# Gram products of the first pair on four array parts, transposes and fillers ahead of them, and the first loads of x shared anew

## The chip, the cores and the metric

The kernel runs on one core of one Trainium2 chip. The metric is the device time of one execution in microseconds (us). TensorE is written PE, VectorE DVE, ScalarE ACT, GpSimd POOL, SyncE SP; SP mostly issues DMAs.

## The reference

A gated delta-rule attention is followed by two feed-forward blocks. Shapes: q, k, v are 4 x 8 x 768 x 48, beta 4 x 8 x 768, all float32.

```
k_n = k / (norm(k, axis=-1) + 1e-06)
state = zeros((B, H, D, D))
for t in range(S):
    y[:, :, t] = q_t @ state
    v_old = state^T k_n_t
    state = state + beta_t * outer(k_n_t, v_t - v_old)
x = y.transpose(0, 2, 1, 3).reshape(3072, 384)
x = ((x @ w_a) * (x @ w_b)) @ w_out              # d_ff 1536
h = x @ w_in                                     # d_ff 2048
out = (max(h, 0) + alpha * min(h, 0)) @ w_out2
```

## The kernel before

**Stages.** The 768 tokens are 12 chunks of 64, taken as 6 pairs. There are 32 sequences (4 batches x 8 heads), held as 16 units of two heads. A unit's two heads lie on partitions 0 to 47 and 64 to 111; units 0 to 7 are half 0, units 8 to 15 half 1, and half 1 keeps its two heads on swapped output partitions. For one pair the kernel transposes k and q, forms gram products of k with k and of k with q, inverts a unit-triangular 64 x 64 matrix per sequence and chunk by a chain of DVE products and sums (the solver, L1000 to L1065), and then runs the two chunks' state recurrence (steps H1, H2, H3, H4, HS, HY). Its result y goes by SBUF-to-SBUF DMAs into `x_raw` (384 features x 512 tokens), is split into a high and a low part (`x_hi` by ACT, `x_lo` by DVE), and feeds the feed-forward units A, BB, O, H, Y of that tile of 512 tokens. Each feed-forward product is three matmuls (high by high, low by high, high by low), L508 to L510. The attention work of pair i+1 is laid between the feed-forward units of tile i. Only pair 0 has nothing beside it.

**What sets the order.** One list, `seq`, is written by hand; every engine walks it and takes the steps that are its own. So the place of a step in `seq` is its place in that engine's queue. Ring buffers and semaphores do the rest.

**Pair 0, up to the solver.** The steps, in the order of the list before:
- `("LTK", 0, b)`, `("LTQ", 0, b)`: loads of k and q with tokens on partitions, one DMA for each batch b. SP issues them, but for k's batch 3, which ACT issues. The q loads wait until the last transposes of k (`TRK` 3) are in PSUM.
- `("F", n)`: a filler, one bf16 matmul of constants (L636), 128x512, into bank n. Nothing reads it.
- `("KS0", b)`: on DVE the squares of k of batch b and their sum (L1073, L1075).
- `("TRK", b)`, `("TRQ", b)`: on PE four transposes of k or q (L547); the copy out of PSUM is ACT's (L858 to L864), but DVE's for `TRK` 3 (L1080).
- `("BP", 0)`: beta of pair 0 is transposed by 12 small matmuls (L599); `("BP", 1)` does the same for all other pairs.
- `("KP",)`: 16 small matmuls move the sums to where they are needed (L555, L557), half of them with `swapped`, an identity with its 32-blocks exchanged, made by DVE at L988.
- `("KN", 0)`: ACT takes their root (L832). `("KI", 0)`: DVE adds 1e-6, inverts, and scales beta (L1094 to L1102).
- `("GK", c, hf)`: the gram products of chunk c and half hf, 32 matmuls 48x64 by 48x64 each (L570). Half 0 uses the array parts (rows 0 to 47, columns 0 to 63) and (rows 64 to 111, columns 64 to 127); half 1 the two crossed parts.
- `("GE", c, hf)`: DVE scales that bank by beta into `gs` (L1154).
- `("DG0", hf)`: the diagonal 32 x 32 blocks of both chunks of half hf go to `dgc`. ACT copies quadrants 0 and 1 (L871, 32x256 each). Quadrants 2 and 3 (`other_blocks`, L402) are POOL's for half 0 and DVE's for half 1.
- `("IN", 0)`: DVE transposes `dgc` into `blk` (L1007), the solver's first step. It waits for all three engines' blocks.

**After it.** PE transposes q, forms the products of k and q (`GQ`, L582: all four parts in turn), `BP` 1, and the transposes and gram products of pair 1 (`TR` L537, `GG` L625) while DVE solves. Then POOL scales v (L1311), and H2 (L672) begins. Fillers stand between the recurrence's steps. The first `F` in bank 0 waits until ACT has copied the last gram products of pair 1 (`sp_free`, L896).

**x of pair 0.** `x_parts()` yields ten pieces of y (heads cut at multiples of 128 features); `x_rows` issues a slice of them. For the second half of the tokens SP takes pieces 0, 3, 6, 9, ACT 1, 4, 7 and POOL 2, 5, 8. Pieces 0 to 2 are features 0 to 127 (kc 0), 3 to 6 kc 1, 7 to 9 kc 2.

## Time and profile before

| what | value |
|---|---|
| runs before | 1041.05, 1044.13, 1044.09 us; median 1044.09 us |
| profiled execution | 1043.06 us, of it 1041.3 us span |
| PE busy | 1015.5 us, 98% of the span |
| DVE, ACT, POOL busy | 55%, 39%, 12% |
| solver of pair 0 begins (`IN`) | 20.05 us |
| first feed-forward matmul | 79.39 us |

Times in rows are us from the span's start. A row "idle before <-releaser" gives how long the engine stood before the instruction and what ended that. PEclk is the clock granted to PE, 1.00 for 2.4 GHz and 0.50 for 1.2 GHz. In the first 22 us of this trace the column reads 1.00 although the matmuls last as long as they do where it reads 0.50, so for that stretch the durations are what counts.

### The profile page before, as it was taken

What the parts mean: (1) busy time and instruction counts of PE and PEld (TensorE: products, weight loads), DVE (VectorE), ACT (ScalarE), POOL (GpSimd) and SP (SyncE); (2) the same over time, 40 slices, a digit from 0 to 9 for tenths busy, and PEclk for the clock granted to TensorE, in tenths of its full rate; (3) what the DMA queues carried; (4) which work ended last, traced back from release to release, by engine and by line L of the source; (5) the groups of instructions that cost most, each with busy time, mean ns of one, the idle gap of its engine ahead of it and who ended that gap; (6) DMA issues with size and microseconds to landing.
All of it is one profiled execution on the core that took longest, in us unless ns stands there. A gap on an engine that the chain in (4) does not pass through costs nothing.

```text
span 1041.3 us, 23976 instructions
## 1 busy us (share of the span) xinstructions
PE 1015.5 (98%) x10049; PEld 854.4 (82%) x10049; DVE 573.2 (55%) x891; ACT 405.9 (39%) x772; POOL 121.3 (12%) x126
## 2 busy tenths in 40 slices
PE   7779999999999999999999999999999999999998
PEld 6557888898888888787889788889888888888898
DVE  6967866554686343486444477544368633322433
ACT  3516445564314344413444422435431333321433
POOL 4324663450000010000001000001000000000000
PEclk9799999999999999999999999999999999999999
DMA  8827998787985566786557596556556445766662
GB/s 117 170 61 246 314 322 276 244 273 240 233 225 165 164 187 195 198 243 182 148 154 248 152 257 194 157 169 199 181 169 195 153 140 184 232 194 194 184 191 80
DMA packets 191738, 203.80 MB, mean 196 GB/s; under 512 B 109232, under 2 KB 139168, under 8 KB 191632
## 3 DMA queue, kind: packets, MB, share of 16 engines
q1 hardware_dynamic: 189040, 200.92, 65.5%
q8 instruction: 81, 1.33, 0.6%
q0 software_dynamic: 896, 1.01, 0.5%
q10 hardware_dynamic: 1696, 0.34, 0.2%
q14 instruction: 25, 0.20, 0.1%
HBM read 166.04 MB, written 31.46 MB: 190 GB/s over the span
## 4 chain that ended last, share of the span: by engine, by line
PE 93%; DVE 4%; issue 1%; ACT 1%; DMA 1%; POOL 0%; SPq 0%; DVEq 0%; ACTq 0%; POOLq 0%
PE bank L508 28%; PE bank L510 27%; PE bank L509 27%; PE bank L625 2%; PE bank L728 1%; PE bank L647 1%; PE bank L672 1%; PE bank L678 1%; PE bank L675 1%; PE bank L693 1%; PE bank L537 1%; PE bank L570 1%; PE bank L722 1%; PE bank L725 1%; DMA k_tok<-in_k_dram 1%
## 5 line engine op out<-in xcount | busy, mean ns | idle before, releaser
L961 ACT CAST g_hi<-g_sb 128x512 fp32r<-128x512 f32 x168 | 104.2, 620 | 246.1 <-DVE g_sb L1242 154.8
L508 PE MATMUL bank<-x_hi,w_two 128*128 128x512 f32 x432 | 171.5, 397 | 1.0 <-DVE x_lo L1231 1.0
L1247 DVE SCALAR_TENSOR_TENSOR g_sb<-f_sb,neg_alpha,e_sb 128x512 f32<-128x512 f32 x96 | 73.7, 768 | 177.5 <-ACT f_sb L958 176.9
L509 PE MATMUL bank<-x_lo,w_two 128*128 128x512 f32 x432 | 168.7, 391 | 0.0
L510 PE MATMUL bank<-x_hi,w_two 128*128 128x512 f32 x432 | 168.7, 391 | 0.0
L1253 DVE TENSOR_TENSOR g_lo<-g_sb,g_hi 128x512 fp32r<-128x512 f32 x168 | 121.1, 721 | 79.4 <-ACT g_hi L961 79.1
L510 PE MATMUL bank<-w_two,g_lo 128*128 128x384 f32 x384 | 129.5, 337 | 0.0
L508 PE MATMUL bank<-w_two,g_hi 128*128 128x384 f32 x384 | 129.4, 337 | 0.0
L509 PE MATMUL bank<-w_two,g_hi 128*128 128x384 f32 x384 | 129.0, 336 | 0.0
L1242 DVE TENSOR_TENSOR g_sb<-e_sb,bank 128x512 f32<-128x512 f32 x72 | 49.5, 687 | 136.0 <-PE bank L510 135.6
L508 PE MATMUL bank<-m_hi,w_two 128*128 128x512 f32 x288 | 118.2, 411 | 0.1
L510 PE MATMUL bank<-m_hi,w_two 128*128 128x512 f32 x288 | 113.5, 394 | 0.0
L509 PE MATMUL bank<-m_lo,w_two 128*128 128x512 f32 x288 | 113.4, 394 | 0.0
L957 ACT ACTIVATE e_sb<-bank 128x512 f32<-128x512 f32 x96 | 57.3, 596 | 132.6 <-PE bank L510 132.6
L950 ACT COPY e_sb<-bank 128x512 f32<-128x512 f32 x72 | 42.3, 587 | 143.1 <-PE bank L510 143.0
L508 PEld LDWEIGHTS bank<-x_hi,w_two 128*128 128x128 f32 x432 | 81.2, 188 | 19.5 <-issue 2.8
L510 PEld LDWEIGHTS bank<-x_hi,w_two 128*128 128x128 f32 x432 | 81.2, 188 | 17.1
L509 PEld LDWEIGHTS bank<-x_lo,w_two 128*128 128x128 f32 x432 | 81.2, 188 | 15.7
L1321 POOL TENSOR_TENSOR w_two<-w_ring,w_two 128x384 fp32r<-128x384 f32 x68 | 79.4, 1181 | 95.6 <-ACT w_two L936 95.5
L508 PE MATMUL bank<-g_hi,w_two 128*128 128x512 f32 x216 | 85.8, 397 | 0.3 <-DVE g_lo L1253 0.3
L509 PE MATMUL bank<-g_lo,w_two 128*128 128x512 f32 x216 | 84.4, 391 | 0.0
L510 PE MATMUL bank<-g_hi,w_two 128*128 128x512 f32 x216 | 84.3, 390 | 0.0
(153 smaller groups left out, 1543.0 us busy)
## 6 DMA issues: line engine op xcount, KB each, us to landing
w_two<-split_scratch SPq DMA_DIRECT2D x340, 384.0 KB, 3.5
split_scratch<-w_two SPq DMA_DIRECT2D x68, 384.0 KB, 4.5
w_ring<-in_moe_w_out_dram SPq DMA_DIRECT2D x28, 192.0 KB, 4.5
q_tok<-in_q_dram SPq DMA_DIRECT2D x24, 192.0 KB, 4.8
out_dram<-o_sb SPq DMA_DIRECT2D x24, 192.0 KB, 3.6
k_tok<-in_k_dram SPq DMA_DIRECT2D x23, 192.0 KB, 4.7
w_ring<-in_moe_w_in_dram SPq DMA_DIRECT2D x16, 192.0 KB, 4.2
x_raw<-y_sb SPq DMA_DIRECT2D x30, 96.0 KB, 2.4
```

Source lines behind the costliest of these rows:

```text
L508: pe.matmul(dst, lhs_hi, rhs_hi, start=start, stop=False)
L509: pe.matmul(dst, lhs_hi, rhs_lo, start=False, stop=False)
L510: return pe.matmul(dst, lhs_lo, rhs_hi, start=False, stop=stop)
L537: mm = pe.transpose(bk[:, j, i], src[:, 2 * g + j].rearrange("p h t -> p (h t)"), ident[:])
L625: mm = pe.matmul(bk[hf][tok(hf, h), 2 * T * j:2 * T * (j + 1)].rearrange("p (i t) -> p i t", t=T), kt(p, hf, w, e, rows), both, start=True ...
L950: act.copy(e_sb[:, f % 2], h_bank[0][:, :]).then_inc(e_ok, 1)
L957: act.activation(e_sb[:, f % 2], h_bank[f % 2][:, :], ACT.Relu).then_inc(e_ok, 1)
L961: act.copy(g_hi[:, j % GR], g_sb[:, j % GR]).then_inc(gh_ok, 1)
L1242: dve.tensor_tensor(g_sb[:, j % GR], e_sb[:, f % 2], h_bank[1][:, :], ALU.mult).then_inc(g_ok, 1)
L1247: dve.scalar_tensor_tensor(g_sb[:, j % GR], f_sb[:, f % 2], neg_alpha[:, f:f + 1], e_sb[:, f % 2], ALU.mult, ALU.add).then_inc(g_ok, 1)
L1253: dve.tensor_tensor(g_lo[:, s], g_sb[:, s], g_hi[:, s].bitcast(F32), ALU.subtract).then_inc(gl_ok, 1)
L1321: pool.tensor_tensor(w_lo[:, r], w_raw[:, r], w_hi[:, r].bitcast(F32), ALU.subtract).then_inc(lo_ok, 1)
```

## The change

- `GK` now takes a chunk, `("GK", c)`, and does both halves in turn, so that successive matmuls go to all four array parts. It waits for the copies of all four `TRK`, and chunk 1 for the root too.
- All `TRK`, `BP` 0 and `KP` stand ahead of the first `GK`. There are 12 fillers among them (3 before).
- ACT copies `TRK` 3 out; the DVE copy is gone. `swapped` is made by POOL, ahead of its other constants, not by DVE.
- `GE` runs chunk by chunk, `DG0` too. ACT still copies quadrants 0 and 1 (eight copies of 32x256). Of quadrants 2 and 3 POOL takes chunk 0 and DVE chunk 1, two copies of 32x512 each.
- `BP` 1 stands between `TRQ` 1 and `TRQ` 2, ahead of `GQ`.
- Second-half pieces of x: SP 0, 3, 7; ACT 1, 4, 9; POOL 2, 5, 6, 8.

```
-        seq += [("F", 3)] * 3 + [("KS0", 0), ("KS0", 1), ("TRK", 0), ("TRK", 1), ("TRK", 2), ("BP", 0), ("GK", 0, 0)]
-        seq += [("KS0", 2), ("KS0", 3), ("TRK", 3), ("KP",), ("KN", 0), ("KI", 0), ("GK", 1, 0), ("GK", 0, 1), ("GK", 1, 1)]
-        seq += [("GE", 0, 0), ("GE", 1, 0), ("DG0", 0), ("GE", 0, 1), ("GE", 1, 1), ("DG0", 1), ("IN", 0)]
+        seq += [("F", 3)] * 5 + [("KS0", 0), ("KS0", 1), ("TRK", 0)] + [("F", 3)] * 3 + [("TRK", 1)] + [("F", 3)] * 2
+        seq += [("KS0", 2), ("KS0", 3), ("TRK", 2), ("TRK", 3), ("BP", 0), ("F", 3), ("F", 3), ("KP",), ("KN", 0), ("KI", 0)]
+        seq += [("GK", 0), ("GK", 1)]
+        seq += [("GE", 0, 0), ("GE", 0, 1), ("DG0", 0), ("GE", 1, 0), ("GE", 1, 1), ("DG0", 1), ("IN", 0)]
...
-        seq += [("TRQ", b) for b in range(B)] + [("GQ", 0), ("GQ", 1), ("GC",), ("BP", 1)]
+        seq += [("TRQ", 0), ("TRQ", 1), ("BP", 1), ("TRQ", 2), ("TRQ", 3), ("GQ", 0), ("GQ", 1), ("GC",)]
...
+        X_SP, X_ACT, X_POOL = (0, 3, 7), (1, 4, 9), (2, 5, 6, 8)
...
-        def other_blocks(engine, hf):
+        def other_blocks(engine, c):
             for i in (2, 3):
-                for c in range(2):
-                    ins = engine.tensor_copy(dgc[quad(i), c * U + UH * hf:c * U + UH * hf + UH, :],
-                                             gs(c)[quad(i), units(hf), SB * (i - 2):SB * (i - 2) + SB])
+                ins = engine.tensor_copy(dgc[quad(i), c * U:c * U + U, :], gs(c)[quad(i), :, SB * (i - 2):SB * (i - 2) + SB])
...
                     for j in range(UH):
-                        for h, rows in enumerate(LOW):
-                            mm = pe.matmul(g0_bank[2 * c + hf][tok(hf, h), T * j:T * (j + 1)], kt(0, hf, j, c, rows),
-                                           kt(0, hf, j, c, rows), start=True, stop=True)
+                        for hf in range(2):
+                            for h, rows in enumerate(LOW):
+                                mm = pe.matmul(g0_bank[2 * c + hf][tok(hf, h), T * j:T * (j + 1)], kt(0, hf, j, c, rows),
+                                               kt(0, hf, j, c, rows), start=True, stop=True)
...
                 elif kind == "DG0":
-                    hf = st[1]
-                    for c in range(2):
-                        act.wait_ge(gk_free, 2 * hf + c + 1)
+                    c = st[1]
+                    for hf in range(2):
+                        act.wait_ge(gk_free, 2 * c + hf + 1)
```

The order on PE from its first matmul, before (L599 is `BP` 0, L555 and L557 are `KP`, L570 is `GK`):

```order
L636 MATMUL bank<-warm 128x512 x3
L547 MATMUL bank<-ident,k_tok 128x128 x12
L599 MATMUL bank<-ident,y_sb 64x2x8 x2
L599 MATMUL bank<-ident,y_sb 32x2x8 x4
L570 MATMUL bank<-kq 64x64 x16
L547 MATMUL bank<-ident,k_tok 128x128 x4
L555 MATMUL bank<-ksum_tok,ident 64x8
L557 MATMUL bank<-ksum_tok,swapped 64x8
```

After it come the other `KP` matmuls and the other three parts of `GK`. Now the same stretch reads:

```order
L636 MATMUL bank<-warm 128x512 x5
L547 MATMUL bank<-ident,k_tok 128x128 x4
L636 MATMUL bank<-warm 128x512 x3
L547 MATMUL bank<-ident,k_tok 128x128 x4
L636 MATMUL bank<-warm 128x512 x2
L547 MATMUL bank<-ident,k_tok 128x128 x8
L599 MATMUL bank<-ident,y_sb 64x2x8 x2
L599 MATMUL bank<-ident,y_sb 32x2x8 x4
L636 MATMUL bank<-warm 128x512 x2
L555 MATMUL bank<-ksum_tok,ident 64x8
L557 MATMUL bank<-ksum_tok,swapped 64x8
```

The first quarter of `GK` has moved behind all transposes and `KP`, and nine fillers stand among the transposes. DVE's queue from the sums of batch 3 to the solver's first step, before (L1154 is `GE`, L402 the blocks):

```order
L1075 TENSOR_REDUCE ksum_tok<-w_sb 128x8
L1080 COPY kz<-bank 128x8x32 x2
L1094 TENSOR_SCALAR knorm<-knorm 128x32
L1097 RECIPROCAL kinv<-knorm 128x32
L1100 TENSOR_TENSOR beta_all<-beta_all,kinv 128x32
L1102 TENSOR_TENSOR beta_all<-beta_all,kinv 128x32
L1154 TENSOR_TENSOR gs_0<-bank,beta_all 128x512
L1154 TENSOR_TENSOR gs_1<-bank,beta_all 128x512
L1154 TENSOR_TENSOR gs_0<-bank,beta_all 128x512
L1154 TENSOR_TENSOR gs_1<-bank,beta_all 128x512
```

And now (the new file's line numbers):

```order
L1069 TENSOR_REDUCE ksum_tok<-w_sb 128x8
L1082 TENSOR_SCALAR knorm<-knorm 128x32
L1085 RECIPROCAL kinv<-knorm 128x32
L1088 TENSOR_TENSOR beta_all<-beta_all,kinv 128x32
L1090 TENSOR_TENSOR beta_all<-beta_all,kinv 128x32
L1142 TENSOR_TENSOR gs_0<-bank,beta_all 128x512 x2
L1142 TENSOR_TENSOR gs_1<-bank,beta_all 128x512 x2
L403 COPY dgc<-gs_1 32x512 x2
L1001 STREAM_TRANSPOSE blk<-dgc 128x1024
```

The copy of `TRK` 3 is gone from it, the two chunks no longer alternate, and the four block copies have become two. ACT's queue in the same stretch, before:

```order
L858 COPY kq<-bank 128x8x64 x2
L860 COPY kz<-bank 128x8x64
L823 COPY beta_all<-bank 128x32
L832 ACTIVATE knorm<-bank 128x32
L871 COPY dgc<-gs_0 32x256 x2
L871 COPY dgc<-gs_1 32x256 x2
L871 COPY dgc<-gs_0 32x256 x2
L871 COPY dgc<-gs_1 32x256 x2
```

And now:

```order
L858 COPY kq<-bank 128x8x64 x2
L860 COPY kz<-bank 128x8x64 x2
L823 COPY beta_all<-bank 128x32
L832 ACTIVATE knorm<-bank 128x32
L871 COPY dgc<-gs_0 32x256 x4
L871 COPY dgc<-gs_1 32x256 x4
```

ACT has one more copy of transposes ahead of the root, and its block copies take chunk 0 first, then chunk 1.

## Rows read from the trace of the kernel before

**Rows 1.** The page: busy time of PE to POOL, and the chain's shares by engine.

```profile
PE 1015.5 (98%) x10049; PEld 854.4 (82%) x10049; DVE 573.2 (55%) x891; ACT 405.9 (39%) x772; POOL 121.3 (12%) x126
...
PE 93%; DVE 4%; issue 1%; ACT 1%; DMA 1%; POOL 0%; SPq 0%; DVEq 0%; ACTq 0%; POOLq 0%
```

**Rows 2.** Chain that ended last, 0 to 90 us: start, duration, what.

```profile
13.12 4.98 PE bank L570 x96
...
20.05 1.97 DVE blk L1007
...
47.40 1.49 POOL r_sb L1311
...
49.47 1.50 PE bank L672 x64
50.98 1.39 PE bank L636 x3
...
65.14 0.76 PE bank L636 x3
...
74.64 3.17 DMA x_raw<-y_sb
...
79.39 0.47 PE bank L508
```

**Rows 3.** Timeline of PE, 0 to 75 us: start, duration, operation, idle before.

```profile
2.60 1.46 PE L636 MATMUL bank<-warm 128*128 128x512 bf16 x3 [2.60 <-DVE inv L984]
...
6.69 1.97 PE L547 MATMUL bank<-ident,k_tok 128*128 128x128 f32 x8 [0.89 <-DMA k_tok<-in_k_dram]
...
24.25 0.25 PE L582 MATMUL bank<-kq 48*64 48x64 f32 x2
...
25.18 0.30 PE L582 MATMUL bank<-kq 48*64 48x64 f32 x2
...
25.43 0.38 PE L582 MATMUL bank<-kq 48*64 48x64 f32 x2
...
26.60 0.38 PE L582 MATMUL bank<-kq 48*64 48x64 f32 x2
...
29.34 0.29 PE L599 MATMUL bank<-ident,y_sb 32*32 32x16 f32 x4 [1.01 <-issue]
...
47.08 1.04 PE L636 MATMUL bank<-warm 128*128 128x512 bf16 x4 [1.93 <-ACT kz L896]
```

**Rows 4.** Source line L547: durations min/median/max in ns, first and last start.

```profile
L547 PE MATMUL bank<-ident,q_tok x16: 274/418/472, 18.0 to 21.9; 128*128 128x128 f32 x16
```

**Rows 5.** Windows of 1 us: length, busy by engine, then PEclk, DMA share, GB/s.

```profile
24.00:25.00 1.00, 0.83 (x56) 0.86 (x60) 0.90 (x4) 0.00 (x0) 0.00 (x0) 1.00 1.44 161
...
26.00:27.00 1.00, 1.00 (x41) 0.88 (x35) 1.00 (x2) 0.00 (x0) 1.00 (x3) 0.50 1.47 177
```

**Rows 6.** Timeline of DVE, 0 to 75 us.

```profile
3.08 1.98 DVE L988 COPY swapped<-ident 128x64 f32<-128x64 f32 x2 [0.47 <-POOL ident L1273]
...
9.30 0.55 DVE L1075 TENSOR_REDUCE ksum_tok<-w_sb 128x8 f32<-128x384 f32 x1
...
14.61 1.29 DVE L1154 TENSOR_TENSOR gs<-bank,beta_all 128x512 f32<-128x512 f32 x2
...
18.85 0.99 DVE L402 COPY dgc<-gs 32x256 f32<-32x256 f32 x4
```

**Rows 7.** Timeline of ACT, 0 to 75 us.

```profile
13.18 0.20 ACT L832 ACTIVATE knorm<-bank 128x32 f32<-128x32 f32 x1 [3.71 <-PE bank L557]
15.33 1.65 ACT L871 COPY dgc<-gs 32x256 f32<-32x256 f32 x4 [1.96 <-DVE gs L1154]
```

**Rows 8.** Timeline of POOL, 0 to 75 us.

```profile
7.05 5.02 POOL L411 DMA_DIRECT2D y_sb<-in_beta_dram  x10 [0.30 <-POOL upper L1286]
15.96 1.52 POOL L402 COPY dgc<-gs 32x256 f32<-32x256 f32 x4 [3.89 <-DVE gs L1154]
```

**Rows 9.** Timeline of ACT, 70 to 90 us.

```profile
78.92 1.33 ACT L943 CAST x_hi<-x_raw 128x512 fp32r<-128x512 f32 x2 [0.40 <-DMA x_raw<-y_sb]
```

More of the change, by code:

```diff
@@ L383, in build @@
         NX = len(list(x_parts()))
-        XP = [[sum(1 for n, x in enumerate(x_parts()) if x[2] == kc and (n % 3 == 2) == gp) for kc in range(KC)] for gp in range(2)]
+        X_SP, X_ACT, X_POOL = (0, 3, 7), (1, 4, 9), (2, 5, 6, 8)
+        XP = [[sum(1 for n, x in enumerate(x_parts()) if x[2] == kc and (n in X_POOL) == gp) for kc in range(KC)] for gp in range(2)]
         def x_rows(queue, p, lo, hi, some, loaded):
             yv = y_sb[:].rearrange("p (b u) s -> p b u s", b=B)
-            for h, e, kc, row, n in list(x_parts())[some]:
+            for h, e, kc, row, n in [list(x_parts())[m] for m in some]:
                 queue.dma_start(x_raw[row:row + n, kc].rearrange("p (b s) -> p b s", b=B)[:, :, lo:hi],
@@ L851, in _ @@
                         ins.then_inc(free[g % 2], 1)
-                elif kind in ("TRK", "TRQ") and st != ("TRK", 3):
+                elif kind in ("TRK", "TRQ"):
                     g = st[1]
@@ L1075, in _ @@
                     dve.tensor_reduce(ksum_tok[:, UQ * b:UQ * b + UQ], squares0(b), AX.X, ALU.add).then_inc(ks0_ok, 1)
-                elif kind == "TRK" and st[1] == 3:
-                    dve.wait_ge(*is_full(1, *st))
-                    src = att[1][:, :].rearrange("p (w e t) -> p w e t", e=2, t=T)
-                    for i in range(2):
-                        ins = dve.tensor_copy(kz0[:, UQ:UH, :, 0, SB * i:SB * i + SB], src[:, :, :, SB * (1 - i):SB * (1 - i) + SB])
-                    ins.then_inc(free[1], 1)
                 elif kind == "KS":
```

34 lines of the change are left out of this document (16 added, 18 removed).

## The prediction

> **What bounds the kernel now.** I read the page first: PE is busy for 98% of the span and carries 93% of the chain that ended last [rows 1]. Then the chain over the first 90 us. There it is not PE that bounds. From the gram products at 13.12 the chain goes to DVE's `blk` at 20.05, stays with the solver on DVE until POOL scales v at 47.40, goes through the recurrence (H2 at 49.47) to the loads of x at 74.64, and reaches the first feed-forward matmul at 79.39 [rows 2]. Everything the change touches lies ahead of 79.39, and after it PE runs the same instructions back to back. So the change is worth what it moves 79.39, through two places: the start of the solver (`IN`, 20.05), and the loads of x. From 20.05 to 47.40 DVE has 27.35 us of dependent work that the change leaves alone; a start that is earlier by some time is handed on whole, if nothing else is late at H2.
>
> **What clock the gram products had.** GQ is already written over four array parts. Its starts go from 24.25 to 25.18 in 16 groups of four (58 ns a group) where the granted clock reads 1.00, and from 25.43 to 26.60 in 11 groups (106 ns) where it reads 0.50 [rows 3, 5]. GK, two parts at a time, took 4.98 us for 96 matmuls, 104 ns a pair [rows 2]: the lower level, 1.2 GHz. The transposes of q say the same, with 418 ns in the middle and 274 at best, the short ones at their end, near 21.9 [rows 4]. So all of GK ran at the lower level, and PE rose after about 3.9 us of transposes of q, from 18.0 on.
>
> **The change, part by part.**
>
> 1. When `KP` can start. It needs the sums of all four batches; DVE ends the last at 9.30 + 0.55 = 9.85 [rows 6]. That stays: the sums wait for k's loads, and PE too waited for them until 6.69 [rows 3]. So the removed `swapped` copies (1.98 us on DVE, ended before that [rows 6]) give nothing there. On PE the new order has 12 fillers, 16 transposes and `BP` 0 ahead of `KP`. At the lower level, 12 x 0.42 (three in 1.46, the last one's tail off), 16 x 0.24 (eight in 1.97) and some 0.5 for `BP` make 9.4 us from 2.60, so PE is there at 12.0. But this is 9 us of dense work without a gap, and the rows above show PE rise after about 3.9 us of such. Rising between 6.4 and 9.4, the rest takes half the time: PE arrives between 9.2 and 10.7. I take `KP` at 10.0, its 16 matmuls and the hand-over as 0.8, and the root at 10.8, against 13.18 before [rows 7]. That the DVE copy of `TRK` 3 goes, and ACT has one more, is hidden: both would be done by 10.3, ahead of the root.
>
> 2. Root to first `GE`. 14.61 - 13.18 = 1.43 before [rows 6, 7], four small DVE operations, unchanged. It holds if GK's chunk 0 is ready, 16 groups x 58 ns = 0.9 us at the higher level: it is. First `GE` at 12.2. At the lower level it is 16 x 106 ns = 1.7 us plus a hand-over, 0.3 later than the root allows.
>
> 3. `GE` to `IN`. Before, GE 3 and 4 had to wait for GK, and `IN` came 20.05 - 14.61 = 5.44 us after the first GE. Now GK is done 1.0 us after chunk 0, so four GE run in 4 x 0.65 = 2.6 us, then DVE's block copies. Before they were four of 256 elements in 0.99 [rows 6]; two of 512 cost between 0.5 and 1.0, and end at 3.6 at most. ACT has eight copies of 0.41, beginning 15.33 - 14.61 = 0.72 after the first GE [rows 6, 7]: 0.72 + 3.3 = 4.0. POOL has 1.52 us of copies from 1.4 on: 2.9 [rows 8]. ACT is last, and with 0.2 for the hand-over `IN` comes 4.2 after the first GE: at 16.4. Gain 3.65 us, bounds 3.0 (PE at `KP` by 10.7) and 4.1 (`KP` in 0.5 and a little on each copy).
>
> 4. What is late next. H2 needs the fillers that wait for ACT's last gram copies: four of them from 47.08, 1.04 us, so PE was free at 48.12 and H2 began at 49.47 [rows 2, 3], a slack of 1.35. With a gain of 3.65 that other chain must move by 2.3. It starts where GK ends (18.10 before, 12.7 now, 5.4 earlier) and at the q loads, which wait for `TRK` 3 (about 12 before, 9.4 now, 2.6 earlier). `BP` 1, with its issue gap of 1.01 us [rows 3], leaves the place between GQ and the transposes of pair 1 and goes where PE waits for q and for ACT anyway. I get 4.5 earlier. It costs nothing here, and it is a rival below.
>
> 5. x. ACT's second cast waited 0.40 us for its DMA [rows 9]. SP's third piece (kc 1) goes to POOL, SP's fourth (kc 2) to ACT. For kc 0, on which 79.39 rests, nothing moves: SP, ACT and POOL each issue one of its pieces first, as before. At most 0.40 goes from the second cast, of which the first x_lo and PE's own three matmuls of kc 0 hide half. I take 0.2 us, bounds 0 and 0.4.
>
> 6. The other moves have one answer, nothing: SP's later loads go as early as they did or earlier, and no feed-forward instruction changes.
>
> Sum: 3.65 + 0.2 = 3.85. The profiled execution took 1043.06, 1.03 below the median of the three runs; of those four values the middle is 1043.6. From it I forecast 1043.6 - 3.85 = 1039.7 (1039.2 from the profiled execution itself).
>
> **A rule that speaks against it.** The DVE copies of `swapped` began at 3.08 and took 1.98 us for 2 x 64 elements a partition, while four copies of 256 took 0.99 [rows 6]: something held them. The Trainium skill (SBUF — State Buffer, Who interferes with whom) says that DVE copies in its fast two-port mode and GpSimd share a port pair, and the one that starts first keeps it for its whole instruction. That agrees with the long row. By that rule the DVE block copies, now beside POOL's, would wait until POOL ends (2.9 after the first GE) and end at 3.9, still ahead of ACT's 4.0; the sum stays unless POOL is late.
>
> **The rivals.**
> - *POOL is late.* Its ten loads of beta ended at 12.07 [rows 8] and now stand behind the two `swapped` copies. If each costs the 1.98 that the pair cost on DVE, the loads end at 16.0, the blocks at 17.5, and `IN` at 17.7: the gain falls by 1.3, to 1041.0. It decides once the shift passes 14.8 - 12.1 = 2.7 us. For it: no row has such a copy on POOL. Against: POOL's own 256-element copies take 0.38 each [rows 8]. An issue gap of 1.0 us inside the fast burst of GK costs about the same [rows 3].
> - *The clock stays low.* PE waits between fillers, or rises only after GK. Then PE is at `KP` at 12.0, the root at 13.1, the first GE at 14.9, GK ends at 16.5, the fourth GE near 18.0, and copies bring `IN` to 19.2. Gain 0.8 + 0.2: 1042.6. For it: 22 us of this trace at the low level. Against: the transposes of q.
> - *The other chain sets H2.* If the transposes and grams of pair 1 move by 0 instead of 4.5 (late q loads, DMAs crowding each other), the gain is the slack, 1.35: 1042.3. It decides below 2.3.
> - *Slower: the recurrence runs at the low level.* PE now idles 2 us, not 1.35, between the fillers and H2, and may then stay low through the steps after it. Three fillers took 1.39 us at 50.98 and 0.76 at 65.14 [rows 2]; the low stretch there cost about 1 us in 3.4. It turns the gain around if 13 us more of the 30 us from 49.47 to 79.39 run low. With 20 us more, 1043.6 - 3.85 + 5.9 = 1045.6. Against: fillers stand at every step, and only one such stretch occurs before.
> - *The order does not take four parts at once.* GQ's pace excludes it, so it has no chance of its own.
>
> **How the numbers follow.** Forecast case 0.55 (1038.5 to 1040.6); POOL late or an issue gap 0.15 (1041.0); clock low 0.20 (1042.6); other chain 0.06 (1042.3); slower 0.04 (1045.6). The range 1037.5 to 1043.3 takes all but the last and some scatter of the runs, which was 3 us before. About 0.3%, 3.1 us, is what a measurement of this kernel can tell from no change. The forecast case clears that bound only in part (1043.6 - 3.1 = 1040.5): faster 0.50, same 0.46, slower 0.04.
>
> **What would show it.** `blk` at 16.4; GK as 64 matmuls in 0.9 us a chunk, at 58 ns a group; the root at 10.8; ACT's last block copy ending just before `blk`; H2 at 45.8 with PE's fillers done before; the first L508 at 75.5. Wrong would be: groups of 106 ns, a DVE wait for POOL ahead of `blk`, PE's H2 fillers ending after the solver, or H2 to L508 longer than 29.9 us.

## The result and the profile after

Thirteen runs of each kernel, taken in turn, gave these times:

| | before | after |
|---|---|---|
| median | 1041.29 us | 1036.97 us |
| lowest, highest | 1040.72, 1044.13 us | 1035.64, 1041.84 us |
| ratio, 95% interval | | 0.9958, 0.9944 to 0.9973 |

The change is faster by 0.42% or 4.3 us at the medians. The forecast was 3.85 us faster, to 1039.7, with 1037.5 to 1043.3 as the range. The size of the gain is about right, but the time lies half a microsecond below the range. The times of the kernel before fall on two levels: of its 13 runs 8 lie between 1040.7 and 1041.6, and 5 between 1043.8 and 1044.1. Three of the four executions from which the forecast took its base of 1043.6 were on the upper one.

The page after shows PE at 98% as in [rows 1]. In the first 90 us of its chain `DMA y_sb<-in_beta_dram` is new and stands ahead of all PE lines.

```profile
PE 1011.7 (98%) x10058; PEld 849.0 (82%) x10058; DVE 570.5 (55%) x885; ACT 406.1 (39%) x773; POOL 122.8 (12%) x127
...
by line: issue 7.9%; DMA y_sb<-in_beta_dram 6.1%; PE bank L508 5.8%; PE bank L510 5.3%; PE bank L509 5.3%; POOL y_sb L411 5.0%; PE bank L537 4.7%; PE bank L582 4.5%; PE bank L636 3.9%; DMA x_raw<-y_sb 3.5%; PE bank L625 3.3%; ACT kz L850 2.
```

PE's timeline, to set beside [rows 3] (start, duration, operation, idle before). L555 is the first matmul of `KP`. The gram products run from 10.54 to 12.7 in groups of four matmuls. 10.64 is the second group and 11.46 the last of chunk 0, so a group takes 58 ns; 12.49 is the last of all 32.

```profile
2.60 2.31 PE L636 MATMUL bank<-warm 128*128 128x512 bf16 x5 [2.60 <-DVE inv L984]
...
7.94 1.13 PE L547 MATMUL bank<-ident,k_tok 128*128 128x128 f32 x8
...
9.97 0.22 PE L555 MATMUL bank<-ksum_tok,ident 128*64 128x8 f32 x1
...
10.54 0.27 PE L570 MATMUL bank<-kq 48*64 48x64 f32 x2
...
10.64 0.23 PE L570 MATMUL bank<-kq 48*64 48x64 f32 x2
...
11.46 0.23 PE L570 MATMUL bank<-kq 48*64 48x64 f32 x2
...
12.49 0.25 PE L570 MATMUL bank<-kq 48*64 48x64 f32 x2
...
17.78 1.42 PE L599 MATMUL bank<-ident,y_sb 128*64 128x64 f32 x24 [3.25 <-DMA y_sb<-in_beta_dram]
...
44.81 1.89 PE L636 MATMUL bank<-warm 128*128 128x512 bf16 x4 [1.75 <-ACT kz L896]
46.63 1.50 PE L672 MATMUL bank<-r_sb,xt 32*32 32x48 f32 x64
```

DVE, ACT and POOL, to set beside [rows 6 to 8]:

```profile
12.09 2.48 DVE L1142 TENSOR_TENSOR gs<-bank,beta_all 128x512 f32<-128x512 f32 x4
14.61 0.85 DVE L403 COPY dgc<-gs 32x512 f32<-32x512 f32 x2
16.23 1.92 DVE L1001 STREAM_TRANSPOSE blk<-dgc 128x1024 f32<-128x1024 f32 x1 [0.76 <-ACT dgc L871]
```

```profile
10.66 0.20 ACT L832 ACTIVATE knorm<-bank 128x32 f32<-128x32 f32 x1 [0.88 <-PE bank L557]
12.82 3.32 ACT L871 COPY dgc<-gs 32x256 f32<-32x256 f32 x8 [1.96 <-DVE gs L1142]
```

```profile
3.43 0.41 POOL L1265 COPY swapped<-ident 128x64 f32<-128x64 f32 x2
...
7.63 5.03 POOL L411 DMA_DIRECT2D y_sb<-in_beta_dram  x10 [0.30 <-POOL upper L1278]
13.45 1.26 POOL L403 COPY dgc<-gs 32x512 f32<-32x512 f32 x2 [0.79 <-DVE gs L1142]
```

So the solver starts at 16.23 instead of 20.05, 3.82 us earlier. The first feed-forward matmul comes at 73.38 instead of 79.39, 6.0 us earlier, and the profiled executions differ by 1043.06 - 1037.62 = 5.4 us. Three milestones show where the parts lie:

| us from the span's start | before | after | earlier by |
|---|---|---|---|
| solver starts (`blk`) | 20.05 | 16.23 | 3.82 |
| H2 of chunk 0 | 49.47 | 46.63 | 2.84 |
| first L508 | 79.39 | 73.38 | 6.01 |

In this profile about 1 us of the solver's gain is lost by H2, and 3.2 us more are won between H2 and the first L508, where the change touches no instruction but the three loads of x. The first is not a fixed property of the kernel after: in its two later profiles (after_again, after_third) H2 came at 45.89 and 45.92.

The time from H2 on is where the two profiles differ most. The chain of waits in HY of chunk 0 (L728, 32 matmuls) and in H4 of chunk 1 (L678), first of before. "issue" is time in which PE waited for nothing that the profile shows.

```profile
59.22 0.69 PE bank L728 x18
59.91 1.12 issue
61.02 0.61 PE bank L728 x14
...
68.02 0.58 PE bank L678 x31
68.60 0.68 issue
69.29 0.54 PE bank L678 x28
```

And the same two steps after:

```profile
55.36 1.03 PE bank L728 x32
...
62.61 1.08 PE bank L678 x56
```

In before PE stood in the middle of each step, 1.12 and 0.68 us, and these gaps are gone. What PE seems to have lacked in them is instructions. The DMA queue of kind "instruction" brings them in packets of 1.33 MB / 81 = 16 KB. In before, PE waited for DVE at the step HS (L693) until 57.63 and no such packet came in that time. One came after the wait, and PE ran dry at 59.91. This is the DMA view of before for 55.5 to 57.6 us, then for 57.6 to 60 us:

```profile
DMA packets 0, 0.00 MB, mean 0 GB/s; under 512 B 0, under 2 KB 0, under 8 KB 0
```

```profile
DMA packets 1, 0.02 MB, mean 7 GB/s; under 512 B 0, under 2 KB 0, under 8 KB 0
...
q8 instruction: 1, 0.02, 3.0%
```

In after, the packet came while PE waited at that same step (51.5 to 53.7 us):

```profile
DMA packets 1, 0.02 MB, mean 7 GB/s; under 512 B 0, under 2 KB 0, under 8 KB 0
...
q8 instruction: 1, 0.02, 2.7%
```

No other DMA ran in these stretches, so no other traffic of the core delayed the packet. What differs is its place: the nine added fillers (each a load of weights and a matmul) move all later instructions of PE 18 places on. The suspicion is that the instruction at which a new packet is asked for then lies ahead of the wait at HS instead of behind it.

### The profile page after: what moved, and what is told of

Its sections match the earlier page's. It is cut to its first block, busy times and chain, and to the rows that moved or that the text cites. A ratio compares the mean times of both kernels' runs of the same rounds, so it can differ in the third digit from the quotient of the medians.

```text
span 1035.9 us, 23990 instructions
## 1 busy us (share of the span) xinstructions
PE 1011.7 (98%) x10058; PEld 849.0 (82%) x10058; DVE 570.5 (55%) x885; ACT 406.1 (39%) x773; POOL 122.8 (12%) x127
## 3 DMA queue, kind: packets, MB, share of 16 engines
q8 instruction: 81, 1.33, 0.6%
## 4 chain that ended last, share of the span: by engine, by line
PE 94%; ACT 2%; issue 1%; DVE 1%; POOL 1%; DMA 1%; SPq 0%; DVEq 0%; ACTq 0%; POOLq 0%
PE bank L508 28%; PE bank L510 27%; PE bank L509 27%; PE bank L625 2%; PE bank L537 1%; PE bank L728 1%; PE bank L647 1%; PE bank L672 1%; PE bank L678 1%; PE bank L675 1%; PE bank L693 1%; ACT kz L850 1%; PE bank L722 1%; PE bank L725 1%; DMA y_sb<-in_beta_dram 1%
## 5 line engine op out<-in xcount | busy, mean ns | idle before, releaser
L508 PE MATMUL bank<-x_hi,w_two 128*128 128x512 f32 x432 | 171.4, 397 | 1.0 <-DVE x_lo L1218 1.0
L508 PE MATMUL bank<-w_two,g_hi 128*128 128x384 f32 x384 | 129.2, 336 | 0.0
L508 PE MATMUL bank<-m_hi,w_two 128*128 128x512 f32 x288 | 118.1, 410 | 0.1
L508 PEld LDWEIGHTS bank<-x_hi,w_two 128*128 128x128 f32 x432 | 81.1, 188 | 19.7 <-issue 2.6
L508 PE MATMUL bank<-g_hi,w_two 128*128 128x512 f32 x216 | 85.8, 397 | 0.3 <-DVE g_lo L1240 0.3
```

Of the source, the lines that this page charges most:

```text
L508: pe.matmul(dst, lhs_hi, rhs_hi, start=start, stop=False)
```

## The experiments

Levels differ between chips by up to about 1 us, so each kernel is read against what ran beside it. The last column counts the executions on the upper level: over 1039.5 us for the kernels built on after, over 1042.5 us for before and shift9. One execution of after_third (2533.56 us) is left out.

| kernel | group | runs | median us | upper level |
|---|---|---|---|---|
| nofill | 1 | 12 | 1041.65 | 10 |
| bp1_late | 1 | 11 | 1037.96 | 1 |
| shift9 (on before) | 1 | 12 | 1041.38 | 1 |
| before beside group 1 | 1 | 28 | 1042.70 | 14 |
| nofill_shift9 | 2 | 12 | 1038.62 | 4 |
| twoparts | 2 | 5 | 1037.74 | 0 |
| beta_early | 2 | 6 | 1037.76 | 0 |
| bp1_late_f4 | 2 | 6 | 1037.20 | 0 |
| before beside group 2 | 2 | 17 | 1043.57 | 9 |
| after_again | 3 | 8 | 1038.08 | 3 |
| after_places | 3 | 12 | 1040.77 | 9 |
| x_old | 3 | 12 | 1037.74 | 2 |
| beta_early_f2 | 3 | 12 | 1037.51 | 3 |
| before beside group 3 | 3 | 31 | 1041.47 | 13 |
| after_third | 4 | 11 | 1037.52 | 2 |
| nofill_shift9_b | 4 | 6 | 1038.06 | 0 |
| pool_blocks | 4 | 12 | 1038.89 | 4 |
| best | 4 | 6 | 1036.97 | 0 |
| before beside group 4 | 4 | 23 | 1041.29 | 7 |

Over all groups the kernel before ran 112 times. 48 of these lie above 1042.5 us with a median of 1044.1, the other 64 have a median of 1041.2. The kernel after ran 32 times: 8 lie above 1039.5, the other 24 have a median of 1037.1.

Each kernel has one profile. In the table, "gap in HY" is the time in which PE waited for nothing that the profile shows inside HY of chunk 0, "ff" is the first feed-forward matmul, and all but the second column are us from the span's start.

| kernel | time | gap in HY | solver | H2 | HS | ff | HS to ff |
|---|---|---|---|---|---|---|---|
| before | 1043.06 | 1.12 | 20.05 | 49.47 | 57.63 | 79.39 | 21.8 |
| before_again | 1045.83 | 1.10 | 20.32 | 49.73 | 57.44 | 81.26 | 23.8 |
| shift9 | 1041.34 | none | 19.78 | 49.19 | 57.56 | 76.96 | 19.4 |
| nofill | 1043.73 | 1.39 | 17.54 | 46.94 | 55.04 | 78.35 | 23.3 |
| nofill_shift9 | 1042.05 | 1.16 | 16.65 | 46.04 | 54.18 | 77.67 | 23.5 |
| nofill_shift9_b | 1037.68 | none | 17.42 | 46.86 | 54.82 | 73.64 | 18.8 |
| after | 1037.62 | none | 16.23 | 46.63 | 53.77 | 73.38 | 19.6 |
| after_again | 1037.19 | none | 16.49 | 45.89 | 54.05 | 73.08 | 19.0 |
| after_third | 1036.87 | none | 16.55 | 45.92 | 53.75 | 72.58 | 18.8 |
| after_places | 1041.78 | 1.12 | 16.46 | 46.86 | 54.93 | 77.88 | 23.0 |
| x_old | 1040.21 | 1.61 | 16.25 | 46.60 | 53.92 | 75.58 | 21.7 |
| twoparts | 1037.87 | none | 16.84 | 46.23 | 54.19 | 73.80 | 19.6 |
| bp1_late | 1037.92 | none | 16.44 | 45.84 | 54.47 | 73.93 | 19.5 |
| bp1_late_f4 | 1036.69 | none | 16.32 | 46.85 | 53.73 | 72.55 | 18.8 |
| beta_early | 1035.78 | none | 16.45 | 45.84 | 52.81 | 71.62 | 18.8 |
| beta_early_f2 | 1037.70 | none | 16.35 | 45.81 | 54.10 | 73.65 | 19.6 |
| pool_blocks | 1036.90 | none | 16.24 | 46.55 | 53.70 | 72.91 | 19.2 |
| best | 1036.65 | none | 16.15 | 45.60 | 53.89 | 72.69 | 18.8 |

So the level of an execution can be read from its profile. The six with a gap in HY are on the upper level and take 21.7 to 23.8 us from HS to the first feed-forward matmul. The other twelve are on the lower level and take 18.8 to 19.6.

**before_again.** No edit.

> The kernel before, once more, for a second profile. In its first profile the chain from H2 (49.47 us) to the first feed-forward matmul (79.39 us) took 29.9 us, with two stretches in it in which PE had no instruction (1.27 us inside HY of chunk 0, near 60 us, and 0.82 us inside H4 of chunk 1, near 69 us); after the change the same chain took 26.6 to 27 us without them. If these gaps belong to the program (theory A: the place of the instructions in PE's stream), they stand at the same matmuls again and the chain takes 29 to 30 us. If they are chance of an execution (theory B: when a fetch of instructions meets the DMA traffic, or the phase of the clock), they are elsewhere or gone, and the chain takes 27 to 30 us. The solver begins at 20.0 +- 0.2 in both.

This one execution took 1045.83 us. The solver started at 20.32, so 0.1 later than the expectation's band. H2 to the first L508 took 31.5 us, longer than the 29 to 30 that theory A had, but the gaps stood at the same matmuls, after 18 of the 32 L728 and in L678, the latter 1.23 us long. That speaks for theory A.

**shift9.** The kernel before, with the places moved and nothing else:

```
+        seq += [("N",)] * 9
         for g in range(2):
             for c in (2, 3):
                 seq += [("GG", c, g)]
...
+                elif kind == "N":
+                    pe.matmul(bank[2][:, 0:8], warm[:, 0:P], warm[:, 0:8], start=True, stop=True)
```

> The kernel before with nine matmuls of 8 columns (constants, bank 2, never read) ahead of the first GG, where PE waits some 0.9 us for ACT anyway. It moves all later PE instructions by 18 places, as the nine added fillers of the change do, and nothing else. Theory A (the place of the instructions in PE's stream decides the gaps in the recurrence): the gaps of 1.27 and 0.82 us move or go, the time falls by 1 to 3 us. Theory B (chance of an execution, or the clock): same time as before within 0.5 us, and both levels of before's times, near 1041 and near 1044, are seen again.

Both gaps are gone. The chain of waits of shift9 (its L731 is L728 of before, its L681 is L678):

```profile
59.15 1.03 PE bank L731 x32
...
66.42 1.03 PE bank L681 x61
```

And the packet came while PE waited at HS, as in after. Eleven of the 12 runs lie between 1040.6 and 1041.8, one at 1045.5, while 14 of the 28 runs of before beside it lie above 1042.5. The median falls by 1.3 us, from 1042.70 to 1041.38. With half of the runs of before on each level, that median falls between the levels, so the counts say more: 1 of 12 against 14 of 28. So the places are a cause, and what they change is how often the upper level occurs. The lower level stays where it was (1041.3 in before of this group).

**nofill.** The kernel after with the early fillers of before:

```
-        seq += [("F", 3)] * 5 + [("KS0", 0), ("KS0", 1), ("TRK", 0)] + [("F", 3)] * 3 + [("TRK", 1)] + [("F", 3)] * 2
-        seq += [("KS0", 2), ("KS0", 3), ("TRK", 2), ("TRK", 3), ("BP", 0), ("F", 3), ("F", 3), ("KP",), ("KN", 0), ("KI", 0)]
+        seq += [("F", 3)] * 3 + [("KS0", 0), ("KS0", 1), ("TRK", 0)] + [("TRK", 1)]
+        seq += [("KS0", 2), ("KS0", 3), ("TRK", 2), ("TRK", 3), ("BP", 0), ("KP",), ("KN", 0), ("KI", 0)]
```

> The kernel after with only the 3 fillers of before at the start; the 9 fillers among the transposes and ahead of KP are gone. Theory 1 (the fillers raise the clock ahead of KP and GK): GK goes at 106 ns a group, PE still reaches KP by 10 us because 5 us of fillers are gone too, GK ends near 14.5 instead of 12.7, and the solver starts 0.8 to 1.6 us later than 16.23, at 17.0 to 17.8; time 0.8 to 1.6 us above the kernel after. Rival (four parts and the order do it all, fillers are idle work): the solver starts at 16.2 to 16.5, same time as after.

The solver started at 17.54, inside theory 1's 17.0 to 17.8: GK went at 106 ns a group, and the root came at 11.43 instead of 10.66. Theory 1 holds for the start and misses the time, which is not 0.8 to 1.6 but some 4 us above after (which ran in other groups). The stream lacks the 18 places, and the profile has both gaps again (1.39 us in L728, 0.99 in L678). Ten of 12 runs are on the upper level; the two others, 1037.2 and 1038.8, show the lower one.

**nofill_shift9 and nofill_shift9_b.** nofill with the nine tiny matmuls of shift9, the second time beside after.

> The kernel after without its 9 added fillers, but with nine matmuls of 8 columns (constants, bank 2, never read) ahead of the first GG: the early clock of nofill with the instruction places of after. In the profiles of before (two) and of nofill PE stood without instructions inside HY of chunk 0 (1.25 to 1.54 us) and inside H4 of chunk 1 (0.8 to 1.4 us); in those of after, bp1_late and shift9, whose streams are 18 places longer there, it did not. Theory A (places in the stream decide these gaps): no gap over 0.5 us between H2 and the first feed-forward matmul, and nearly all runs at nofill's lower level, 1037 to 1039 us; the nine fillers are then worth 1.3 us or so through the clock and some 2 to 3 us through the places. Theory B (the gaps are chance, or come with the early clock): runs as in nofill, most near 1041.6.

> The kernel after without its nine added fillers but with nine tiny matmuls later on, a second time, now beside the kernel after on one chip. Whatever the difference to after_third is, it is the fillers' early clock alone, since the places in the recurrence are the same. Theory 1: GK or part of it at 106 ns a group, solver's start 16.6 to 17.6 instead of 16.3, median 0.4 to 1.5 us above after_third. Rival (the fillers are worth nothing but their places): median within 0.3 us.

With nine tiny matmuls the median of nofill falls from 1041.65 to 1038.62, with 8 of 12 runs at the lower level. That is theory A, but not its "nearly all": the profiled execution itself was on the upper level (1042.05), with a gap of 1.16 us in HY and a granted clock of 0.50 from 56 to 60 us. So places set the odds, not every execution.

The solver's starts disagree too. In nofill_shift9 it was 16.65, because GK ran at 58 ns a group without the nine fillers. These are the second and the last group of chunk 0:

```profile
11.06 0.22 PE L571 MATMUL bank<-kq 48*64 48x64 f32 x2
...
11.88 0.23 PE L571 MATMUL bank<-kq 48*64 48x64 f32 x2
```

In nofill_shift9_b GK ran at 106 ns a group, and the solver started at 17.42, against 16.55 in after_third beside it. The instructions up to there are the same in both. So without the fillers GK had the low clock in two profiles of three (nofill is the other), and with them in none of the twelve profiles. Where the low clock was avoided, that was worth 0.9 us at the solver's start. The medians beside each other are 1038.06 and 1037.52, a difference of 0.5 us with a scatter as large as that, so what of it reaches the end is not settled.

**after_again and after_third.** No edit.

> The kernel after, once more, on the chip of this group, as the base for the three beside it. Solver's start 16.2 to 16.5 us, no gap over 0.5 us inside HY or H4, times mostly 1036 to 1038.

> The kernel after, a third time, as the base of this group. Solver's start 16.2 to 16.5 us; most runs 1036.5 to 1038.3.

The solver started at 16.49 and 16.55, H2 to the first L508 took 27.2 and 26.7 us, and neither profile has a gap in HY or H4. The medians are 1038.08 and 1037.52, against 1036.97 on the first chip: that is the scatter between groups.

These two profiles change a reading of the first. PE again stood for beta at `BP` 1 (3.02 and 2.33 us), but the fillers ahead of H2 had ended by the time the solver's chain was ready, and H2 came 29.4 us after the solver's start, as in before. In after's first profile it came 30.4 us after it. HS came at 53.77, 54.05 and 53.75 in the three, so this difference at H2 did not reach HS. The earlier H2 ran at a lower clock: from 48 to 50 us the granted clock was 0.56 and 0.72 in the later two, and 0.94 in after.

**after_places.** The places of after moved on until they stand to the packets as in before. 119 matmuls with their weight loads are 238 places; with the 18 of the fillers that makes 256, which fills one packet of 16 KB if an instruction has 64 bytes:

```
-        seq += [("TRQ", 0), ("TRQ", 1), ("BP", 1), ("TRQ", 2), ("TRQ", 3), ("GQ", 0), ("GQ", 1), ("GC",)]
+        seq += [("TRQ", 0), ("TRQ", 1)] + [("N",)] * 119 + [("BP", 1), ("TRQ", 2), ("TRQ", 3), ("GQ", 0), ("GQ", 1), ("GC",)]
```

> The kernel after with 119 matmuls of 8 columns (constants, never read) ahead of BP 1, where PE waits 3.3 us for beta anyway. They move all later PE instructions by 238 places; with the 18 of the nine fillers (9 load and matmul pairs) that is 256 in all against before, the size in instructions of one fetch of 16384 bytes at 64 bytes each, so the recurrence's instructions meet the fetches where they met them in before. Theory A (places decide the gaps in the recurrence): PE again stands 1.2 to 1.5 us inside HY of chunk 0 and 0.8 to 1.4 us inside H4 of chunk 1; at least half of the runs are 2 to 4 us above after_again. Theory B (the gaps do not depend on places): no such gaps, time within 0.7 us of after_again, solver's start unchanged at 16.2 to 16.5 in both theories.

The gaps are back at the very matmuls. The chain of waits of after_places (its L730 is L728, its L680 is L678):

```profile
56.52 0.69 PE bank L730 x18
57.21 1.12 issue
58.33 0.65 PE bank L730 x14
...
65.84 0.54 PE bank L680 x32
66.38 1.27 issue
67.65 0.54 PE bank L680 x29
```

Between 52.8 and 54.9 us, while PE waited at HS, no DMA packet came; the one packet came after it:

```profile
DMA packets 1, 0.02 MB, mean 7 GB/s; under 512 B 0, under 2 KB 0, under 8 KB 0
...
q8 instruction: 1, 0.02, 3.1%
```

The solver started at 16.46 as in after_again (16.49). Nine of 12 runs are above 1039.5, and the median is 2.7 us above after_again. Theory A is borne out in both directions: shift9 takes the gaps out of before's profile and most runs off its upper level, after_places puts them into after's (9 of 12 runs on the upper level, against 8 of 32 of after over all groups). The two profiles with a gap in spite of after's places are told below x_old.

**twoparts.** The loops over half and unit exchanged, so that two array parts work at a time:

```
-                    for j in range(UH):
-                        for hf in range(2):
+                    for hf in range(2):
+                        for j in range(UH):
```

> The kernel after with GK doing half 0, then half 1 of a chunk, so only two array parts work at a time; order, waits and fillers as after. Theory 1 (four parts are worth their pace): 32 pairs of 58 ns or so a chunk, GK from 10.5 to 14.3 instead of 12.7, the solver starts 0.4 to 1.2 us later than 16.23, and so does the end. Rival (ACT's eight block copies set the solver's start anyway): within 0.3 us of after.

GK ran until 14.2, as forecast, instead of 12.7. The solver started at 16.84, only 0.3 to 0.6 later than in the three profiles of after; 0.2 of the 0.6 was a later root (10.87). So theory 1's 0.4 to 1.2 is met at its lower end or missed. The median is 1037.74 with no after in its group. It is 0.8 above after's first median, but within what chips differ by.

**bp1_late and bp1_late_f4.** BP 1 behind GQ; the second, by the last two lines alone, has four more fillers ahead of H2.

```
-        seq += [("TRQ", 0), ("TRQ", 1), ("BP", 1), ("TRQ", 2), ("TRQ", 3), ("GQ", 0), ("GQ", 1), ("GC",)]
+        seq += [("TRQ", b) for b in range(B)] + [("GQ", 0), ("GQ", 1), ("GC",), ("BP", 1)]
...
-        seq += [("XT", 0)] + [("F", 0, R16 + 14)] * 3 + [("F", 0, ROWS)]
+        seq += [("XT", 0)] + [("F", 0, R16 + 14)] * 3 + [("F", 0, ROWS)] * 5
```

> The kernel after with BP 1 behind GQ, as before the change. In the profile of after, PE stood 3.25 us at BP 1 for the loads of beta (17.78 us), and the chain that ended last went over that wait, the transposes, the grams of pair 1 and four fillers to H2 at 46.70, while the solver was ready near 45.5. Theory 1 (this wait is on the path): H2 0.8 to 1.3 us earlier, time 0.8 to 1.3 us below after. Rival (the q loads and ACT's copies set that chain, BP 1's own 2.5 us come back behind GQ): within 0.4 us of after.

> bp1_late with four more fillers right ahead of H2, where its PE idled 1.45 us and then ran H2, H3 and their fillers at the lower clock (H2 to HS 8.63 us, against 7.14 in after's profile). Theory C (what PE does in the 2 us ahead of H2 decides the clock of the recurrence's first steps): the clock is up by H3, H2 to HS in 7.2 to 7.8 us, time 0.5 to 1.5 us below bp1_late. Rival (phase of the clock): same as bp1_late within 0.5 us, or later by up to 0.8 us where the eight fillers themselves run at the lower clock and end after the solver.

In bp1_late H2 came at 45.84, 0.8 earlier than in after's first profile, as theory 1 had it (but no earlier than the 45.89 and 45.92 of the later two), and the time is not below after's. H2 to HS took 8.63 us instead of 7.14. In this profile PE stood 1.45 us ahead of H2 and ran H2, H3 and the fillers at the lower level: three fillers 1.39 us as in [rows 2] at 50.98. In after the four fillers ahead of H2 ran late and slowly (1.89 us), but without a gap, and the next three took 0.90. bp1_late_f4 has H2 at 46.85 and H2 to HS in 6.88 us, less than forecast, and a median of 1037.20, which is 0.8 below bp1_late but in another group. Its eight fillers made H2 a microsecond later, and the faster steps behind it gave that back: HS came at 53.73, against 54.47 in bp1_late and 53.77 in after.

The other profiles say the same, with one exception. Fourteen have no gap between H2 and HS. In three of them the fillers ended just at H2 (after, pool_blocks, bp1_late_f4), and H2 to HS took 6.88 to 7.15 us. In ten PE had idled 0.4 to 1.7 us in between, and it took 7.71 to 8.63. The exception is beta_early: 0.59 us of idling, and 6.97.

**beta_early and beta_early_f2.** The loads of beta right behind `swapped`; the second with two more fillers ahead of H2.

```
             ins.then_inc(sw_ok, 1)
+            load_beta(pool, 2, C, b1_ld)
             pool.memset(upper[:], 1.0).then_inc(gz, 1)
...
-        seq += [("XT", 0)] + [("F", 0, R16 + 14)] * 3 + [("F", 0, ROWS)]
+        seq += [("XT", 0)] + [("F", 0, R16 + 14)] * 3 + [("F", 0, ROWS)] * 3
```

The last two lines are beta_early_f2's alone; the load that stood behind the masks goes.

> The kernel after with POOL's ten loads of beta issued right behind its two copies of swapped, at 3.8 us instead of 7.6 us, ahead of the masks. Theory 1 (the late beta is what set H2 in after's profile): BP 1 no longer waits 3.3 us, GQ starts 2 us earlier, H2 is set by the solver at 45.5 instead of 46.6; time 0 to 1 us below after. Rival 1 (bp1_late has shown it: H2 earlier by 0.8 us, but PE then idles ahead of H2, runs it at the lower clock and gives it back): H2 earlier, H2 to the first feed-forward matmul longer, time within 0.5 us of after. Rival 2 (the loads of beta crowd k's loads at 3 to 6 us): KP and the solver's start later than 16.23 by more than 0.3 us.

> beta_early with two more fillers ahead of H2. Theory C (PE kept busy ahead of H2 brings the higher clock to H2 and H3): H2 at 45.5 to 46.3 us, H2 to the first feed-forward matmul 25.5 to 27 us, time 0.5 to 1.5 us below after_again, as beta_early's own profile (71.6 us for the first feed-forward matmul, 1035.8 us) had it by chance. Rival (phase of the clock decides, fillers only shift it): median within 0.5 us of after_again.

BP 1 no longer waits for beta, and H2 is set by the solver at 45.84 and 45.81, as in the two later profiles of after (45.89, 45.92) with the wait. So the wait cost nothing that can be told apart there. beta_early's profile has the shortest H2 to L508 but one, 25.8 us, and 1035.78 us, against rival 1's forecast that this stretch would be longer; its median is 1037.76 all the same, in a group without after. beta_early_f2 took 27.8 us there, not the 25.5 to 27 forecast, and its median is 0.6 below after_again with 3 of 12 runs at the upper level. That is just inside theory C's 0.5 to 1.5, though the stretch that was to give it came out longer. The difference is within the scatter, and neither theory is shown.

**x_old.** The pieces of x shared as before.

> The kernel after with the pieces of x shared as before (SP 0, 3, 6, 9; ACT 1, 4, 7; POOL 2, 5, 8). The prediction gave the new sharing 0.2 us, bounds 0 to 0.4. In after's profile the first feed-forward product was not faster for it: the third cast waited 0.61 us for its DMA, and the third group of matmuls started 2.0 us after the first, against 1.7 in before. Theory 1 (0.2 us gained): 0.2 us above after_again, which scatter hides. Theory 2 (POOL's fourth piece is late): same or up to 0.4 us below after_again; the third group of matmuls starts at most 1.8 us after the first.

```
-        X_SP, X_ACT, X_POOL = (0, 3, 7), (1, 4, 9), (2, 5, 6, 8)
+        X_SP, X_ACT, X_POOL = (0, 3, 6, 9), (1, 4, 7), (2, 5, 8)
```

Median 0.3 below after_again, less than the scatter: the new sharing is worth nothing that can be measured. The profile of x_old was taken on the upper level (gap in HY 1.61 us), so its third group is no witness. The timeline of ACT after shows what the new sharing did to the casts; it stands beside [rows 9]:

```profile
72.78 0.62 ACT L943 CAST x_hi<-x_raw 128x512 fp32r<-128x512 f32 x1 [0.27 <-DMA x_raw<-y_sb]
74.01 0.62 ACT L943 CAST x_hi<-x_raw 128x512 fp32r<-128x512 f32 x1 [0.61 <-DMA x_raw<-y_sb]
```

The second cast waits 0.27 instead of 0.40, and the third, which did not wait before, now waits 0.61. after_again has 0.28 and 0.68.

x_old's profile bears on the places as well. Up to the first feed-forward matmul it has PE's instructions in the places of after, and still PE stood in HY, this time after 9 of the 32 matmuls and not after 18:

```profile
55.51 0.41 PE bank L728 x9
55.92 1.61 issue
57.53 1.15 PE bank L728 x23
```

Here too no packet came while PE waited at HS; this is the DMA view of x_old for 51.9 to 53.9 us:

```profile
DMA packets 0, 0.00 MB, mean 0 GB/s; under 512 B 0, under 2 KB 0, under 8 KB 0
```

nofill_shift9 shows the same, also after 9 of the 32. The link between the gap and the packet holds in all 18 profiles: in the six with a gap in HY no packet came in the 1.85 us ahead of HS, and in the twelve without one exactly one did. But the suspicion that a fixed instruction asks for the packet is not enough, since here the same instructions met it differently. What else decides it is open.

**pool_blocks and best.** POOL does ACT's last two block copies; best is beta_early_f2 with that.

```
+                        if c and hf:
+                            continue
                         act.wait_ge(gk_free, 2 * c + hf + 1)
...
+            pool.wait_ge(gk_free, 4)
+            for i in range(2):
+                ins = pool.tensor_copy(dgc[quad(i), U + UH:2 * U, :], gs(1)[quad(i), units(1), SB * i:SB * i + SB])
```

> The kernel after with ACT's last two block copies (quadrants 0 and 1 of chunk 1, half 1) done by POOL, which ended at 14.7 us while ACT ended at 16.1 and DVE waited 0.76 us for ACT. Theory 1 (ACT's eight copies set the solver's start, as the prediction had it): the solver starts 0.5 to 0.8 us earlier, at 15.4 to 15.8. H2 in after's profile was set by ACT's gram copies and the fillers, not by the solver, so: theory 1a (slack is used up, the other chain sets H2) time as after_third within 0.3 us; theory 1b (the other chain begins with ACT's copies of q, which also come 0.8 us earlier) time 0.4 to 0.8 us below. Rival: POOL and DVE hold each other up, start no earlier than 16.2.

> beta_early_f2 with the block copies of pool_blocks: beta early, two more fillers ahead of H2, POOL takes two of ACT's copies. Solver's start 15.4 to 15.8, H2 at 45.0 to 45.6, as both chains come earlier. Theory 1 (both chains are handed on whole): median 0.7 to 1.5 us below after_third. Rival (clock phase and gaps scatter more than that): median within 0.5 us.

ACT ended at 15.60, but POOL's two copies ran from 15.03 to 16.10, 1.07 us, and DVE now waited for POOL. Timelines of POOL, then of DVE in pool_blocks:

```profile
13.73 1.26 POOL L403 COPY dgc<-gs 32x512 f32<-32x512 f32 x2 [1.38 <-DVE gs L1144]
15.03 1.07 POOL L1289 COPY dgc<-gs 32x256 f32<-32x256 f32 x2
```

```profile
14.89 0.96 DVE L403 COPY dgc<-gs 32x512 f32<-32x512 f32 x2
16.24 1.92 DVE L1003 STREAM_TRANSPOSE blk<-dgc 128x1024 f32<-128x1024 f32 x1 [0.39 <-POOL dgc L1289]
```

POOL's copies of 256 elements took 0.54 each beside DVE's, against 0.38 in [rows 8] and 0.63 for twice the elements just before; DVE's two took 0.96 against 0.85 in after. The Trainium skill (SBUF — State Buffer, Who interferes with whom) says that copies of DVE in its two-port mode and of GpSimd block each other fully. The trace agrees in direction only. From the rows without overlap the four copies would take 0.85 + 0.76 = 1.61 us in turn (an estimate), and from 14.89 to 16.10 they took 1.21. From the first GE to the solver's start it took 3.86 us instead of 4.14: 0.3 us won, not the 0.5 to 0.8 forecast, and the root was 0.2 later, so that the solver started at 16.24, inside the rival's "no earlier than 16.2". The median of 1038.89 is 1.4 above after_third's, with 4 of 12 runs on the upper level. best has its solver's start at 16.15, H2 at 45.60, and a median of 1036.97, 0.6 below after_third, in six runs, none of them on the upper level. Its lead is within the scatter, so no version is shown to beat after.

## Why the prediction was wrong where it was, and right where it was

- **The base: this is the step that failed.** The sum was 1043.6 - 3.85 = 1039.7, and its first term was mis-sized. It was the middle of four executions, three of them on before's upper level; the median of 13 runs was 1041.29, which is 2.3 of the 2.7 us by which 1039.7 was too high. From 1041.3 the same sum gives 1037.4, 0.5 above the measured median. The forecast saw the 3 us between the runs and called it scatter. The runs show two levels in its place, 64 of 112 executions of before about 1041.2 and 48 about 1044.1, and every profile on the upper one has a gap in HY.
- **What bounds, and the clock GK had: right.** GK ran at 58 ns a group in after, and at 106 in nofill without the fillers. The forecast had 58 and 106. That the fillers were needed for it is not shown: nofill_shift9 had 58 without them.
- **Step 1, when KP starts: right.** `KP` at 9.97 (forecast 10.0), the root at 10.66 (10.8). DVE's sums bound it.
- **Step 2, root to first GE: right.** 1.43 us forecast, 12.09 - 10.66 = 1.43 measured.
- **Step 3, GE to `IN`: right.** 4.14 us against 4.2, ACT last, DVE 0.76 us idle for it. The DVE copies took 0.85, inside the 0.5 to 1.0. The solver starts at 16.23 (16.49 and 16.55 in the later profiles), forecast 16.4. The rule that the forecast set against it was not put to the test: POOL's blocks ended at 14.71, 0.1 after DVE's began.
- **Step 4, what is late next: right at H2 in two profiles of three, but not for its reason.** It said that `BP` 1 goes "where PE waits for q and for ACT anyway" and that the other chain moves 4.5 us. But PE stood 2.3 to 3.3 us there for the loads of beta, which landed at 17.6 in after. In that profile the last fillers ahead of H2 began 2.3 us earlier than before, at 44.81 instead of 47.08, and took 1.89 us at the low level instead of 1.04, so H2 moved by 2.84 and not by 3.65. In after_again and after_third the solver set H2, at 45.89 and 45.92 where the forecast had 45.8. HS came within 0.3 us of the same time in all three, so the wait is not shown to have cost anything at the end.
- **Step 5, x: too large.** 0.2 forecast, nothing measured (x_old 0.3 below after_again).
- **Step 6, "The other moves have one answer, nothing": a term put at nothing, wrongly.** No instruction of the recurrence changes, but all move 18 places in PE's stream. In shift9 that alone took before's upper level from 14 of 28 runs to 1 of 12, and in after_places undoing it raised after's median by 2.7 us. Over all groups the share of runs on the upper level falls from 48 of 112 in before to 8 of 32 in after. The two medians that were compared both lie on the lower level, so this term hardly enters the measured 4.3 us; it is what made the base treacherous. The one issue gap shown in the rows was priced as a rival (an issue gap in GK, 1.0 us, a loss). The gaps in the recurrence, on the path, were in the same trace but not looked at.
- **The size of the gain: right, with some luck.** Level by level the gain is 1041.2 - 1037.1 = 4.1 us, beside the 3.85 forecast. Between profiles without a gap (shift9 against the three of after) the solver starts 3.2 to 3.6 us earlier, HS comes 3.5 to 3.8 earlier and the first feed-forward matmul 3.6 to 4.4. So most of the gain is the solver's start handed on, as forecast. That the 1.0 us which after's first profile lost at H2 came back through faster steps behind it was not foreseen, and there the forecast was lucky. The profiled pair of before and after differ by 5.4 us because only one of them has the gaps.
- **The rivals.** POOL late: no, `swapped` took 0.41 us there. Clock low: no, though it was so in two of three profiles without the fillers (17.54 and 17.42). Other chain: it set H2 in one of three profiles, 1.0 us late. Slower through the recurrence's clock: no, H2 to the first feed-forward matmul took 26.7 to 27.2 us in the profiles of after, not over 29.9.

What stays open: why 8 of 32 executions of after are on the upper level, and why nofill_shift9 and x_old had the gap in HY although their places were those of after; what asks for the next packet; and how much of the 0.9 us that the fillers can give the solver's start reaches the end.

## What to carry to other kernels

When the runs of a kernel fall on two levels, find out on which level the profiled execution is before a forecast is based on it, and look along the path for "issue" gaps. They are time to be won, and an edit elsewhere can win or lose it by moving instructions. Take a second profile of a kernel before a wait of a microsecond is explained: here H2 was set by different chains in three profiles of the same kernel. A step that is moved off the path still has its loads: say when the last of them lands, behind which queue.
